# Attention: three local tiles are scored ahead of the pooled steps, and four tiles' products with v follow eight rounds on

### What is the reference?

```python
# B, H, S, D = 2, 8, 576, 64
q_d, k_d, v_d = (a.reshape(B, H, S // 4, 4, D).mean(axis=3) for a in (q, k, v))
out_up = np.repeat(sm_attn(q_d, k_d, v_d), 4, axis=2)
scores = np.where(abs(i - j) < 4, scale * q @ k.T, -1e9)
x = out_up + softmax(scores) @ v                # (1152, 512) tokens
e = argmax(x @ w_gate)                          # 8 experts, capacity 288
x = gate * (relu(x @ w1[e]) @ w2[e])            # 512 -> 1024 -> 512
h = x @ w_in                                    # 512 -> 2048
out = (h * tanh(softplus(h))) @ w_out
```

### Which lines change?

Local tiles 0 to 2 are now steps 0 to 2, ahead of the pooled steps of batch 0; local tile 3 follows these, and the rest is as before. Only tiles 0 and 1 of q and k are transposed before the first round; tiles 2 to 8 follow in rounds 0 to 6, keys first, and their sums by fours in rounds 0 to 6 as well. The product of a local tile with v comes eight rounds after its scores for tiles 0 to 2, and in round t + 8 for every tile t; pooled steps keep a distance of two rounds. The transposed probabilities of tiles 0 to 3 are kept in the four slots of raw until then, and the first expert's weights are loaded into each slot once its product is done. The mask, the bf16 identity and the triangle come as 16-bit words from memory and are no longer cast on VectorE; the rows that repeat pooled outputs are written by ScalarE in rounds 1 to 6. The number of rounds stays 19.

```diff
--- before.py
+++ after.py
+STEPS = ([("local", t) for t in range(3)] + [("down", 0, 0, 0), ("down", 0, 0, 1), ("down", 0, 1, 0), ("local", 3)]
          + [("down", 1, 0, 0), ("down", 1, 0, 1), ("down", 1, 1, 0)] + [("local", t) for t in range(4, NT)])
 NS = len(STEPS)
-FIRST_B1 = 7
...
+FIRST_DOWN = (STEPS.index(("down", 0, 0, 0)), STEPS.index(("down", 1, 0, 0)))
+
+
+LAG_X = 8
+HELD = NT // 2
+ROUNDS = NT + LAG_X + 2
+
+
+def local_step(t):
+    return STEPS.index(("local", t))
+
+
+def attended(n):
+
+    downs = [m for m in (n - 2,) if 0 <= m < NS and STEPS[m][0] == "down"]
+    return downs + [local_step(t) for t in (n - LAG_X,) if 0 <= t < NT]
+
+
+ATT = [m for n in range(ROUNDS) for m in attended(n)]
+RANK = {m: i for i, m in enumerate(ATT)}
+assert sorted(ATT) == list(range(NS))
+
+
+POOLED_IN = {0: (0,), 1: (1, 2), 2: (3, 4), 3: (5,), 4: (6,), 5: (7,), 6: (8,)}
...
         def qk_banks(t):
 
-            if t < AHEAD:
-                return (4, 5) if t % 2 == 0 else (6, 7)
-            return TB, TB
-
-        def q_tile(n):
-
-            t = n + Q_STEP
-            return t if AHEAD <= t < NT else None
-
-        def k_tile(n):
-            return q_tile(n - 1)
+            return (6, 7) if t == 1 else (4, 5)
+
+        def turned(n):
+
+            return n + 2 if 0 <= n < NT - 2 else None
+
+        def prt(n):
+
+            if STEPS[n][0] == "local" and STEPS[n][1] < HELD:
+                return raw[:, STEPS[n][1], 0:H * P]
+            return prT[:, prt_turn(n) % 2, :]
+
+        def prt_turn(n):
+
...
+        def x_turn(n):
+
+            return n - LAG_X - 1 if 0 <= n - LAG_X - 1 < NT else None
+
+        def count_turn(n):
+
+            return n - LAG_X - 2 if 0 <= n - LAG_X - 2 < NT else None
...
             def load_qk(t):
                 slot3 = t % 3
                 if t >= 3:
-                    sp.wait_ge(s_tk, t - 2)
-                for i, src in enumerate((q, k)):
+                    sp.wait_ge(s_tq, t - 2)
+                for i, src in ((1, k), (0, q)):
...
-            for t in range(AHEAD):
+            for t in range(6):
                 load_qk(t)
                 if t == 1:
+                    sp.dma_start(c16[:, :], consts16).then_inc(s_c16, 16)
+                if t == 3:
                     sp.dma_start(cst[:, C_ID + P:C_ALL], consts[:, C_ID + P:C_ALL]).then_inc(s_cst, 16)
-                    sp.dma_start(wg[:, :, :], w_gate.rearrange("(k p) e -> p k e", p=P)).then_inc(s_wg, 16)
             load_v4(0)
             load_v4(1)
-            for t in range(AHEAD, AHEAD + 2):
+            for t in range(6, 8):
                 load_qk(t)
-            sp.wait_ge(s_zero, 3)
+            sp.dma_start(wg[:, :, :], w_gate.rearrange("(k p) e -> p k e", p=P)).then_inc(s_wg, 16)
+            sp.wait_ge(s_zero, 2)
             for g in range(BPB):
                 load_vwin(g)
-            for t in range(AHEAD + 2, NT):
-                load_qk(t)
+            load_qk(8)
             load_v4(2)
             load_v4(3)
             for g in range(BPB, NB):
@@ -396,6 +444,7 @@
                 sp.dma_start(raw[:, i, :].rearrange("p (k f) -> p k f", k=K1), expert_units(e)[i]).then_inc(s_raw[i], 16)
 
             for i in range(4):
+                sp.wait_ge(s_av, RANK[local_step(i)] + 1)
                 load_unit(0, i)
             sp.wait_ge(s_scat, 16 * NT)
...
             def pt_copy(n):
                 act.wait_ge(s_pt, n + 1)
-                if n >= 2:
-                    act.wait_ge(s_av, n - 1)
+                if prt_before(n) is not None:
+                    act.wait_ge(s_av, RANK[prt_before(n)] + 1)
                 if STEPS[n][0] == "down":
                     rows = QROWS[STEPS[n][2]]
                     a = ps[0:KD, 6:8, 0:4 * rows]
-                    b = prT[0:KD, n % 2, 0:8 * rows].rearrange("p (a b) -> p a b", a=2)
+                    b = prt(n)[0:KD, 0:8 * rows].rearrange("p (a b) -> p a b", a=2)
                 else:
                     a = ps[0:WIN, 6:8, :]
-                    b = prT[0:WIN, n % 2, :].rearrange("p (a b) -> p a b", a=2)
+                    b = prt(n)[0:WIN, :].rearrange("p (a b) -> p a b", a=2)
                 copy(b, a).then_inc(s_ptc, 1)
...
-            def x_copy(n):
-                if is_local(n):
-                    t = STEPS[n][1]
-                    act.wait_ge(s_av, n + 1)
-                    if t == NT - 1:
-                        act.wait_ge(s_zf, 16)
-                    copy(x_sb[:, t, :], ps[:, XB, :]).then_inc(s_avc, 1)
+            def x_copy(m):
+                t = STEPS[m][1]
+            def rep_rows(dst):
+
+                copy(dst.rearrange("p b (h m) -> p (b h) m", h=H),
+                     cst[OD_ROWS:P, C_REP:C_REP + P].unsqueeze(1).to_broadcast([P - OD_ROWS, dst.shape[1] * H, P])
+                     ).then_inc(s_rep, 1)
...
-            for t in range(AHEAD):
+            for t in range(2):
+                k_copy(t)
                 q_copy(t)
-                k_copy(t)
-            for n in range(NS + 4):
-                if k_tile(n) is not None:
-                    k_copy(k_tile(n))
-                if is_local(n - 3):
-                    xt_copy(STEPS[n - 3][1])
-                if is_local(n - 4) and n - 4 < NS - 1:
-                    gate_exp(STEPS[n - 4][1])
+            act.wait_ge(s_cb, 5)
+            for n in range(ROUNDS):
+                if x_turn(n) is not None:
+                    xt_copy(x_turn(n))
+                if count_turn(n) is not None and n < ROUNDS - 1:
+                    gate_exp(count_turn(n))
                 if n < NS:
                     exps(n)
-                x_copy(n - 2)
+                if turned(n) is not None:
+                    k_copy(turned(n))
+                    q_copy(turned(n))
+                if is_local(n - 2) and n - 2 in attended(n):
+                    x_copy(n - 2)
                 if 0 <= n - 1 < NS:
                     pt_copy(n - 1)
-                if q_tile(n) is not None:
-                    q_copy(q_tile(n))
+                for m in attended(n):
+                    if is_local(m) and m != n - 2:
+                        x_copy(m)
+                if n == 1:
+                    act.wait_ge(s_cst, 16)
+                if 1 <= n < 1 + HELD:
+                    rep_rows(raw[OD_ROWS:P, n - 1:n, 0:H * P])
+                if 1 + HELD <= n < 3 + HELD:
+                    rep_rows(prT[OD_ROWS:P, n - 1 - HELD:n - HELD, :])
...
             V = nc.vector
             V.memset(warmb[:, :], 1.0).then_inc(s_warm, 1)
-            dve.wait_ge(s_cst, 16)
-            dve.wait_ge(s_id, 16)
-            V.tensor_copy(maskb[:, :, :], cst[:, C_MASK:C_MASK + 4 * WIN].rearrange("p (v w) -> p v w", v=4)).then_inc(s_cb, 1)
-            V.tensor_copy(identb[:, :], ident).then_inc(s_cb, 1)
-            V.tensor_copy(trib[:, :], cst[:, C_TRI:C_TRI + P]).then_inc(s_cb, 1)
+            V.memset(prT[BLK:OD_ROWS, :, :], 0.0).then_inc(s_cb, 1)
+            V.memset(raw[BLK:OD_ROWS, :, 0:H * P], 0.0).then_inc(s_cb, 1)
             V.memset(onesb[:, :], 1.0).then_inc(s_cb, 1)
             V.memset(zero8[:, :], 0.0).then_inc(s_cb, 1)
             V.memset(cum[:, 0, :], 0.0).then_inc(s_cb, 1)
 
-            V.tensor_scalar(dump[:, :], toks, float(E * CAP), None, ALU.add).then_inc(s_cb, 1)
-            V.tensor_copy(toku[:, :], toks).then_inc(s_cb, 1)
-            V.memset(prT[BLK:OD_ROWS, :, :], 0.0).then_inc(s_cb, 1)
-            V.tensor_copy(prT[OD_ROWS:P, :, :].rearrange("p b (h m) -> p (b h) m", h=H),
-                          cst[OD_ROWS:P, C_REP:C_REP + P].unsqueeze(1).to_broadcast([P - OD_ROWS, 2 * H, P])).then_inc(s_cb, 1)
+            def lists():
+
+                dve.wait_ge(s_cst, 16)
+                V.tensor_scalar(dump[:, :], toks, float(E * CAP), None, ALU.add).then_inc(s_lists, 1)
+                V.tensor_copy(toku[:, :], toks).then_inc(s_lists, 1)
...
-            for t in range(AHEAD):
-                pooled(t)
-            for n in range(NS + 4):
+            for n in range(ROUNDS):
                 if 0 <= n - 1 < NS:
                     norm(n - 1)
                 if n < NS:
                     stats(n)
-                if is_local(n - 4):
-                    place(STEPS[n - 4][1])
-                if k_tile(n) is not None:
-                    pooled(k_tile(n))
+                if count_turn(n) is not None:
+                    place(count_turn(n))
+                for t in POOLED_IN.get(n, ()):
+                    pooled(t)
                 if is_down(n - 2):
                     od_copy(n - 2)
-                if is_local(n - 3):
-                    route(STEPS[n - 3][1])
+                if x_turn(n) is not None:
+                    route(x_turn(n))
+                if n == FIRST_DOWN[0]:
+                    lists()
...
@@ -1095,12 +1153,14 @@
 
             def attend(n):
                 pe.wait_ge(s_ptc, n + 1)
-                if n >= 1:
-                    pe.wait_ge(s_avc, n)
+                if RANK[n] >= 1:
```

(221 more changed lines are left out.)

### Where does the old version spend its time?

How to read it: one execution, slowest core, us unless ns; L and a number is a source line. 1 busy time by engine, 2 the same in 40 slices (tenths; PEclk the granted TensorE clock), 3 DMA queues, 4 the chain that set the end, 5 groups by cost and what they waited for, 6 DMA issues and landing times.

```text
span 487.9 us, 10262 instructions
## 1 busy us (share of the span) xinstructions
PE 454.2 (93%) x3622; PEld 421.1 (86%) x3623; DVE 288.1 (59%) x678; ACT 213.1 (44%) x461; POOL 128.2 (26%) x121
## 2 busy tenths in 40 slices
PE   7779899788877999999999999999999999999993
PEld 7678788678877999999999989999999999999982
DVE  2867899597410111011111189988888888888883
ACT  2234543451231333332232466656666666655541
POOL 8242703512000000000000455623353333353202
PEclk9979999997999999999999999999999999999999
DMA  9997997202476898898676513421232212141001
GB/s 193 196 181 149 222 365 263 88 24 88 159 244 220 269 363 320 259 344 300 206 255 227 157 44 48 83 78 51 77 119 56 73 46 84 43 153 43 0 0 64
DMA packets 71861, 75.08 MB, mean 154 GB/s; under 512 B 32784, under 2 KB 47504, under 8 KB 71824
## 3 DMA queue, kind: packets, MB, share of 16 engines
q1 hardware_dynamic: 70096, 69.85, 49.5%
q0 software_dynamic: 1728, 4.72, 2.6%
HBM read 65.12 MB, written 9.44 MB: 153 GB/s over the span
## 4 chain that ended last, share of the span: by engine, by line
PE 75%; DVE 12%; issue 4%; SPq 2%; DMA 2%; ACT 2%; POOL 1%; POOLq 0%; DVEq 0%; ACTq 0%
PE ps L1014 72%; SPq L351 2%; DVE mx L800 1%; PE ps L1231 1%; DVE sm L810 1%; DVE pr L804 1%; POOL vwin L502 1%; DMA qk_tok<-in_k 1%; DMA xg<-x_by_expert 1%; DMA x_by_expert<-x_sb,xslot 1%; PE ps L1033 1%; DVE lgd L857 0%; PE ps L1027 0%; DVE oh L861 0%; PE ps L1087 0%
## 5 line engine op out<-in xcount | busy, mean ns | idle before, releaser
L526 POOL TENSOR_TENSOR wiL<-raw,wiH 128x512 fp32r<-128x512 f32 x48 | 62.0, 1295 | 258.8 <-ACT wiH L575 160.8
L1014 PE MATMUL ps<-xe,raw 128*128 128x128 f32 (+2 forms) x512 | 70.0, 298 | 4.4 <-issue 3.9
L1014 PE MATMUL ps<-hid,raw 128*128 128x128 f32 (+2 forms) x512 | 71.4, 297 | 2.4 <-issue 2.0
L1014 PEld LDWEIGHTS ps<-xe,raw 128*128 128x128 f32 x512 | 68.7, 191 | 5.2 <-issue 4.4
L1014 PEld LDWEIGHTS ps<-hid,raw 128*128 128x128 f32 x512 | 69.2, 191 | 3.0 <-issue 3.0
L1014 PE MATMUL ps<-x2H,wiH 128*128 128x384 f32 x192 | 64.9, 338 | 0.2 <-DVE x2L L930 0.2
L1014 PE MATMUL ps<-x2H,wiL 128*128 128x384 f32 x192 | 64.6, 336 | 0.0
L1014 PE MATMUL ps<-x2L,wiH 128*128 128x384 f32 x192 | 64.4, 336 | 0.0
L930 DVE TENSOR_TENSOR woL<-wo_in,woH 128x1024 f32 x8 | 9.8, 1225 | 83.2 <-ACT woH L575 83.2
L1014 PE MATMUL ps<-woH,gH 128*128 (+1 forms) x144 | 56.8, 394 | 2.0 <-DVE gL L930 2.0
L1014 PE MATMUL ps<-woL,gH 128*128 (+1 forms) x144 | 56.6, 393 | 0.0
(11 more groups left out here) (128 smaller groups left out, 742.1 us busy)
## 6 DMA issues: line engine op xcount, KB each, us to landing
raw<-in_moe_w SPq DMA_DIRECT2D x32, 1024.0 KB, 6.2
raw<-in_moe_w_in SPq DMA_DIRECT2D x24, 512.0 KB
x_by_expert<-x_sb SPq DMA_DIRECT2D x1, 4608.0 KB, 15.7
xg<-x_by_expert SPq DMA_DIRECT2D x8, 512.0 KB, 3.6
wo_in<-in_moe_w_out SPq DMA_DIRECT2D x8, 512.0 KB, 7.0
v<-in_v SPq DMA_DIRECT2D x4, 576.0 KB
qk_tok<-in_q SPq DMA_DIRECT2D x8, 256.0 KB, 4.7
qk_tok<-in_k SPq DMA_DIRECT2D x8, 256.0 KB, 5.2
```

The lines of the kernel that those rows point to most:

```text
L526: nc.gpsimd.tensor_tensor(wiL[:, r, :, :], raw_wi_tile(r), wiH[:, r, :, :].bitcast(F32), ALU.subtract).then_inc(s_wil, 1)
L1014: return T.matmul(out_, a, b, start=start, stop=stop, skip_group_check=True)
```

### How fast was the old version?

| | us |
|---|---|
| median of three runs | 490.55 (489.43 to 494.81) |
| profiled execution, its own time | 489.67 |
| its span | 487.9 |
| TensorE busy in the span | 454.2 |
| VectorE busy in the span | 288.1 |
| last gated row scaled (end of the attention rounds) | 118.46 |
| first matmuls of the experts | 127.80 |

### What was predicted before the run?

The prediction took the attention's rounds, ending in one serial chain, as the bound. A start 9.7 us earlier and 14 rounds in 76 instead of 77.0 us gave 10.7 us, of which 8.5 were kept: 482 us, range 476 to 489.

### What happened to the run time?

The edit cost 1.7% of the run time.

The changed kernel takes 499.85 us (median of four runs, 498.48 to 501.16), against 491.35 us of the kernel before (median of four runs beside it): ratio 1.0167, interval 1.0121 to 1.0213. It is slower by 8.5 us. (Ratios are taken from undisturbed runs alone, so they need not be the quotient of the medians.) The traced span grew from 487.9 to 496.7 us.

What follows compares the result with a forecast made beforehand.

Steps and rivals of the forecast that it cites:

- The start: Before the rounds: waiting for two tiles instead of five puts the first row maximum at 14 us, 9.7 us earlier.
- the four dense rounds at the end: Late attention rounds, with VectorE nearly always busy: four rounds counted at 6.1 us each.
- The tail: Attention after the fifteenth row maximum: the last four rounds were said to stay unchanged.
- the experts would merely shift: Behind the attention: the experts follow it and were assumed to shift with it; no size of its own.
- the count of the 14 rounds: First to fifteenth row maximum: 76 us in all, against 77.0 us before, with the fifteenth at 90 us.
- eight at 4.9 us: Term of the count of the attention's 14 rounds: eight rounds at 4.9 us each.
- the wait of VectorE before the fourth maximum: At 39.14 us in the old kernel: most of its 4.28 us removed, by products with v behind the pooled steps.
- 2.2 of its 10.7 us back for clock and late loads: Allowance on the whole gain: of 10.7 us, 8.5 kept, because the clock and late loads can eat a part.
- The rival that was named for a slower end: Attention: seven early rounds at 8.0 us, seven later at 5.5, about 499 us; chance of over 1% slower 0.11.

### Why was the prediction wrong?

The main cause of the slowdown is two waits of TensorE that the new order of the steps opens in engines with programs in a fixed order, and the low clock after each. The first: GpSimd sums v of batch 1 only after placing the last pooled output of batch 0, and the pooled steps of batch 0 had been moved to one step before those of batch 1. TensorE stood 4.07 us before the first pooled product of batch 1, then worked at a granted clock of 0.62 at 70 to 80 us, and one round took 14.9 us, where it takes 6.6 once the sums are moved. The second: a pooled product shares its bank with transposed queries, whose copy stood behind an exponential on ScalarE; TensorE stood 5.04 us before the first pooled product of batch 0, with a clock of 0.58 at 40 to 50 us. With the sums moved ahead alone, the ratio to the kernel before fell from 1.0167 to 1.0012; with the copies moved alone, to 1.0059; with both, the kernel took 486.24 us, ratio 0.9888. Moving two orders, and removing no work, turned a loss of 8.5 us into a gain of 5.5 us.

In what follows a round is measured from the start of one step's row maximum on VectorE to that of the next; 15 steps give 14 such differences. What was right:

- The start. The prediction put the first row maximum at 14 us, 9.7 us earlier than before. It came at 12.39 us, 11.3 us earlier.
- Two of the four dense rounds at the end. All four were counted at 6.1 us. The last two took 6.1 us, with VectorE busy 9.3 of 10 us at 100 to 110 us; the two ahead of them took 6.8 and 9.0 us.
- The tail. From the fifteenth maximum to the experts' matmuls it was 27.1 us before (127.80 - 100.69) and 27.5 after (138.94 - 111.46), as assumed. That the experts would merely shift was not quite so: of the 11.1 us by which they began later, 2.3 came back behind that point.

What was wrong:

- The step that failed is the count of the 14 rounds: four at 6.1, two at 6.2 and eight at 4.9 us, 76 us in all. It measured 99.1 us. The count added up the work of each engine in a round, above all of VectorE, and asked of no wait whether its releaser keeps its slack under the new order. Of the 23 us, 12.6 are the two waits and their clock: with both orders changed, the rounds took 86.5 us.
- The other 10.5 us are terms of the count that were put too small. With both orders changed, the first eight rounds took 47.9 us, where eight at 4.9 are 39.2: 8.7 us. Two waits that are left in them are part of it: 2.27 us for the same bank, with a clock of 0.66 at 40 to 50 us, and the one for pooled sums that is told below. The last six rounds took 38.6 us instead of 36.8, and more than that excess stands in a single round of 9.0 us, whose cause is open.
- Even the early rounds in which TensorE had no long wait (from the fourth maximum to the sixth) took 5.6 to 5.8 us with or without these changes, not 4.9. VectorE sums the new tile by fours before it goes on with the softmax, and so waits 1.7 us in each for ScalarE's copy of q, as its timeline after the change shows. That this wait sets their length is read from the timeline; no run moved these sums.

```profile
34.20 0.69 DVE L831 TENSOR_REDUCE qdT<-qT 128x128 f32<-128x512 f32 x1 [1.72 <-ACT qT L623]
...
39.98 0.69 DVE L831 TENSOR_REDUCE qdT<-qT 128x128 f32<-128x512 f32 x1 [1.71 <-ACT qT L623]
```

- The prediction had the wait of VectorE before the fourth maximum (4.28 us at 39.14 us in the kernel before) go away. The round that it ended took 8.0 us before and 8.0 us after: TensorE now waited 3.55 us for the pooled sums of tiles 3 and 4 before the first pooled scores.

```profile
27.68 2.00 PE L1074 MATMUL ps<-warmb 128*128 128x160 bf16 x16 [3.55 <-DVE kdT L831]
```

- The prediction kept 2.2 of its 10.7 us back for clock and late loads. Filling the two longest waits with dummy matmuls, with no operand ready sooner, took the ratio from 1.0167 to 1.0032, so keeping the clock up in these two places was worth about 6.6 us. No run shows a cost of the transfers.
- The rival that was named for a slower end had 499 us, close to the 499.85 measured, but for another reason: seven early rounds at 8.0 us each, 56 us, and seven later ones at 5.5. The early ones took 47.9 us and the later ones 51.2, and the largest loss fell in a later round, that of the first product of batch 1. It was right by accident.

The wait before the first pooled product of batch 1 could have been read beforehand. In the kernel before, GpSimd's third placement began at 47.51 us, the sums behind it ran from 50.26 to 58.42 us, and TensorE first used them at 72.87 us: 14.5 us of slack. Four local steps stood between the two pooled groups, and the new order leaves one. At 5.5 us a step, three steps fewer take an estimated 16.5 us away, more than the slack.

The Trainium skill, page "PSUM — Partial Sum Buffer", section "Engine vs sequencer instructions", says that the queues of ScalarE, VectorE and GpSimd are strict FIFO. The trace agrees: TensorE waited for GpSimd's sums until 72.3 us while GpSimd had first sat out two waits for pooled outputs, of 7.11 and 1.76 us, and with the program's order changed the first sum ran at 51.89 us, right behind the first placement. The page "TensorE: Matmul & The Clock Gate" of the Trainium skill, Part 1, has the low clock as the default that activity lifts. The trace agrees: the same 16 matmuls took 2.79 us after 4.07 us of idle time and 1.50 to 1.54 us when the wait was gone or filled.

### What carries over to other kernels?

When steps are reordered, list for each engine the work that stands between the moved steps in its own program, and measure how much slack the old order gave it; a sum by busy time does not see it. A quiet helper engine (here GpSimd, busy 26% of the span) can hold the whole pipeline if its next job stands behind a wait for the pipeline itself. And count a long wait of TensorE at about twice its length where the clock falls behind it: here the round with 4.07 us of waiting lost 8.3 us, and cutting the other wait from 5.04 to 2.27 us gained 5.3. A wait that can't be removed can be filled with dummy matmuls, which bought 6.6 us here.

### What did the runs show that was not expected?

Filling both waits gained about as much (6.6 us) as removing the costlier of them, that of 4.07 us (7.6 us); the two gains lie within each other's uncertainty.

The length of a wait alone did not tell whether the clock would fall. In the changed kernel the second pooled product of batch 0 followed a wait of 2.46 us and took 1.54 us, with a granted clock of 1.00 at 55 to 60 us. With the two longer waits filled it followed a wait of 2.45 us and took 2.63 us, and the stage of 50 to 60 us ran at 0.66:

```profile
52.01 2.63 PE L1074 MATMUL ps<-vd,prT 72*96 72x64 f32 x16 [2.45 <-ACT qT L623]
```

The step from the twelfth to the thirteenth maximum took 8.9 to 9.0 us in the changed kernel and in all four variants, where its neighbours take 6.8 and 6.1. In TensorE's timeline of the changed kernel the product of a local tile breaks there into pieces:

```profile
97.53 0.74 PE L1074 MATMUL ps<-vwin,prT 128*64 128x64 f32 x17
98.48 0.40 PE L1074 MATMUL ps<-vwin,prT 128*64 128x64 f32 x6 [0.21 <-issue]
99.24 0.50 PE L1074 MATMUL ps<-vwin,prT 128*64 128x64 f32 x9 [0.36 <-issue]
```

ScalarE and VectorE stood until 99.35 and 99.29 us for a releaser that the profile does not name. GpSimd had just issued its first two indirect scatters, at 96.41 and 97.86 us; in the kernel before, TensorE's matmuls broke up in the same way at 92.87 to 94.36 us, right behind four scatters issued at 88.65 to 92.64 us. Whether these or the fetching of code are the reason was not tried and stays open.
